# Attention, feed-forward and experts on one core: woven streams shifted by a level, q's transposes copied by VectorE, first expert summed without weights

**Trace summary.** One profiled execution on the slowest core, in us unless ns is written; L12 is line 12 of the kernel. 1 busy time (PEld: TensorE's weight loads), 2 busy tenths in 40 slices (PEclk: granted clock), 3 DMA queues, 4 the chain that ended last, 5 costly groups with the idle time before them and its releaser, 6 DMA issues.

```text
span 2938.8 us, 49949 instructions
## 1 busy us (share of the span) xinstructions
PE 2448.5 (83%) x22046; PEld 2160.4 (74%) x22046; DVE 1618.7 (55%) x2473; ACT 900.9 (31%) x1421; POOL 258.0 (9%) x199
## 2 busy tenths in 40 slices
PE   1365355455477999998999999999999999999999
PEld 1254344344375888866998999899999999999998
DVE  7877877878757988865333333333333333333333
ACT  3143133224227988871112111211111111111111
POOL 0000000000004666550000000000000000000000
PEclk8566666666668999999999999999999999999999
DMA  2001101201115000001000000000000000000001
GB/s 73 4 34 58 44 16 58 79 2 58 37 51 174 1 1 1 1 22 43 1 22 22 2 21 22 22 1 22 22 22 1 22 22 22 1 22 22 1 11 54
DMA packets 62279, 82.02 MB, mean 28 GB/s; under 512 B 27504, under 2 KB 44144, under 8 KB 62064
## 3 DMA queue, kind: packets, MB, share of 16 engines
q1 hardware_dynamic: 62064, 78.83, 8.3%
HBM read 64.67 MB, written 14.16 MB: 27 GB/s over the span
## 4 chain that ended last, share of the span: by engine, by line
PE 68%; DVE 2%; ACT 1%; issue 1%; DMA 1%; POOL 0%; SPq 0%; ACTq 0%; DVEq 0%; POOLq 0%
PE bank L801 22%; PE bank L803 22%; PE bank L802 22%; PE bank L355 1%; DVE KQ L425 0%; PE bank L391 0%; PE bank L368 0%; PE bank L406 0%; DMA Wg<-in_moe_w_gate 0%; POOL gl L937 0%; DVE W L425 0%; ACT AT L616 0%; PE bank L307 0%; PE bank L408 0%; DMA entry<-in_moe_w_out 0%
## 5 line engine op out<-in xcount | busy, mean ns | idle before, releaser
L1114 ACT ACTIVATE Hh<-bank 128x512 fp32r<-128x512 f32 x384 | 229.7, 598 | 1314.9 <-PE bank L803 1314.9
L1076 DVE SCALAR_TENSOR_TENSOR Hl<-bank,Hh 128x512 fp32r<-128x512 f32 x384 | 265.6, 692 | 520.5 <-ACT Hh L1114 520.2
L1082 DVE SCALAR_TENSOR_TENSOR acc<-bank,Pw,acc 128x384 f32<-128x384 f32 x384 | 237.2, 618 | 506.6 <-PE bank L803 506.6
L803 PE MATMUL bank<-W2h,Hl 128*128 128x384 f32 x1536 | 514.1, 335 | 0.0
L801 PE MATMUL bank<-W2h,Hh 128*128 128x384 f32 x1536 | 514.0, 335 | 0.0
L802 PE MATMUL bank<-W2l,Hh 128*128 128x384 f32 x1536 | 513.6, 334 | 0.0
L803 PE MATMUL bank<-x_rest,W1l 128*128 128x512 f32 x960 | 374.8, 390 | 0.0
L802 PE MATMUL bank<-x_rest,W1h 128*128 128x512 f32 x960 | 374.6, 390 | 0.0
L801 PE MATMUL bank<-x_rest,W1h 128*128 128x512 f32 x960 | 373.9, 389 | 0.0
L801 PEld LDWEIGHTS bank<-W2h,Hh 128*128 128x128 f32 x1536 | 288.3, 188 | 3.1
L802 PEld LDWEIGHTS bank<-W2l,Hh 128*128 128x128 f32 x1536 | 288.3, 188 | 3.1
(11 more groups left out here) (160 smaller groups left out, 3610.1 us busy)
## 6 DMA issues: line engine op xcount, KB each, us to landing
entry<-in_moe_w SPq DMA_DIRECT2D x32, 768.0 KB, 5.5
x_rest<-x_store SPq DMA_DIRECT2D x10, 768.0 KB, 8.0
entry<-in_a_re SPq DMA_DIRECT2D x8, 576.0 KB, 3.9
entry<-in_a_im SPq DMA_DIRECT2D x8, 576.0 KB, 5.0
entry<-in_q SPq DMA_DIRECT2D x8, 576.0 KB, 6.6
K<-in_k SPq DMA_DIRECT2D x8, 576.0 KB, 7.7
Vs<-in_v SPq DMA_DIRECT2D x8, 576.0 KB, 6.2
x_store<-yh SPq DMA_DIRECT2D x16, 288.0 KB, 3.4
```

The costliest lines, as they stand in the source:

```text
L803: return pe.matmul(out, al, bh, start=False, stop=last)
L1076: ve.scalar_tensor_tensor(out=Hl[hb][:, f, :], in0=bank[f][:, :], scalar=0.0, in1=Hh[hb][:, f, :].bitcast(F32), op0=ALU.max, op1=ALU.subtr ...
L1082: ve.scalar_tensor_tensor(out=row, in0=bank[4 + t][:, 0:D], scalar=Pw[:, n * PT + t, e:e + 1], in1=row, op0=ALU.mult, op1=ALU.add).then_in ...
L1114: ac.activation(Hh[hb][:, f, :], bank[f][:, :], ACT.Relu).then_inc(A.sem, A.tick("hidden_high", u, n, f))
```

**Old kernel.**

| what | us |
|---|---|
| median of three runs | 2941.44 (2940.82 to 2942.5) |
| profiled execution: time / span | 2940.09 / 2938.8 |
| busy over the span: TensorE matmul / VectorE / ScalarE / GpSimd | 2448.5 / 1618.7 / 900.9 / 258.0 |
| 0 to 900 us: TensorE's transposes (L307) waited for VectorE's q and k (QK) | 110.9 in 8 waits |
| the same, prefixes of segments (L332, EX) and segment products (L324, PG) | 81.3 and 69.4, 8 waits each |
| TensorE's idle time before the first column sum of the balancing (L1017, at 1334.80) | 8.72 |

**Reference program.**

```python
# attention: B=4, H=8, S=768, D=48; state D x D, per-channel complex decay
scale = np.minimum(mag, 0.999) / (mag + 1e-06)      # mag = |a|
for t in range(S):
    new_re = ar * S_re - ai * S_im
    new_im = ar * S_im + ai * S_re
    S_re, S_im = new_re + k[t] v[t]^T, new_im
    y[t] = q[t] @ S_re
x = y as 3072 tokens x 384
# feed forward: 384 -> 2048 -> 384, g = P(h) / (Q(h) + 1e-6), a cubic over a quadratic
x = g(x @ w_in) @ w_out
# experts: E=8, 384 -> 1024 -> 384, every token through every expert
P = exp(x @ w_gate - max)
for _ in range(8):
    P /= P.sum(1, keepdims=True) + 1e-09
    P /= P.sum(0, keepdims=True) + 1e-09
    P *= N / E
out = sum over e of P[:, e:e+1] * (relu(x @ w1[e]) @ w2[e])
```

**Change tried.** Attention: `woven` takes its side streams in a given order with their steps. TensorE's `natural` begins a step later, and VectorE's `tail` a step later; the tail goes ahead of `natural`, one part a step, with an output part in one piece. VectorE copies q's six transposed groups out of PSUM instead of ScalarE. Experts: the maximum goes through two TensorE instructions (a transpose and a spread) and VectorE instead of GpSimd; the first expert's outputs are summed without the weights P and multiplied by them in half 2; the balancing steps follow every second group from group 4 on; the accumulator is no longer cleared.

```diff
-WEAVE_TAIL = (2, 2, 1, 1, 1, 1, 1, 1, 1, 1, 1)
+WEAVE_TAIL = (1,)
+LATER = (0,)
...
-def woven(main, natural, tail):
+def woven(main, *others):
 
     for k, _ in enumerate(main):
-        for steps, other in ((WEAVE_NATURAL, natural), (WEAVE_TAIL, tail)):
+        for other, steps in others:
             for _ in range(steps[min(k, len(steps) - 1)]):
                 next(other, None)
...
 # TensorE, attention
-                pe.wait_ge(A.sem, A.at(*TURNS[turn_at[name] - 2]))
+                before = TURNS[turn_at[name] - 2]
+                by = V if before[0] == "component" and GROUPS[before[2]][0] == "q" else A
+                pe.wait_ge(by.sem, by.at(*before))
...
-                        if c % 2:
-                            if c == c0 + n_c - 1:
-                                ins.then_inc(T.sem, T.tick("y", u, i))
-                            yield
+                    ins.then_inc(T.sem, T.tick("y", u, i))
                     yield
...
-                woven(unit(u), natural(u + 1) if u + 1 < NU else iter(()), tail(u - 1) if u else iter(()))
+                woven(unit(u), (tail(u - 1) if u else iter(()), WEAVE_TAIL), (natural(u + 1) if u + 1 < NU else iter(()), LATER + WEAVE_NATURAL))
...
 # VectorE, attention
                 tt(KP[:, :, 1, :], nat(K[:, :]), nat(im), ALU.mult, "k_turned", u)
                 yield
+                yield
+                for i in range(6):
+                    ve.wait_ge(T.sem, T.at("turned", u, "q", i))
+                    copy(four_steps(QT[u % 2], i), turn_bank("component", u, 6 + i)[0:HD2, :].rearrange("p (t n) -> p n t", t=4),
+                         "component", u, 6 + i)
+                    if i % 3 == 2:
+                        yield
...
-                woven(unit(u), natural(u + 1) if u + 1 < NU else iter(()), tail(u - 1) if u else iter(()))
+                woven(unit(u), (tail(u - 1) if u else iter(()), LATER + WEAVE_TAIL), (natural(u + 1) if u + 1 < NU else iter(()), WEAVE_NATURAL))
...
 # experts
+        FIRST_SUM, EVERY = 4, 2
+        def sum_after(g):
+
+            step, off = divmod(g - FIRST_SUM, EVERY)
+            return step if off == 0 and 0 <= step < SINKHORN else None
...
+            def between(g):
+                if g == 0:
+                    pe.wait_ge(V.sem, V.at("row_max"))
+                    pe.matmul(bank[6][0:1, 0:P], small[:, 7:8], ident[:, :], is_transpose=True, start=True, stop=True).then_inc(
+                        T.sem, T.tick("max_turned"))
+                if g == 1:
+                    pe.wait_ge(V.sem, V.at("max"))
+                    pe.matmul(bank[6][:, P:P + 1], ones[0:1, :], small[0:1, 8:9], start=True, stop=True).then_inc(T.sem, T.tick("max_spread"))
+                if sum_after(g) is not None:
+                    pe.wait_ge(V.sem, V.at("column_sums", sum_after(g)))
+                    pe.matmul(bank[7][:, 256:256 + E], ones[:, :], colv[:, :], start=True, stop=True).then_inc(
+                        T.sem, T.tick("column_sums", sum_after(g)))
...
-                            ve.scalar_tensor_tensor(out=row, in0=bank[4 + t][:, 0:D], scalar=Pw[:, n * PT + t, e:e + 1], in1=row,
-                                                    op0=ALU.mult, op1=ALU.add).then_inc(V.sem, V.tick("added", u, n, t))
+                            if u == 0:
+                                ve.tensor_copy(row, down_bank(u, n, t)[:, 0:D]).then_inc(V.sem, V.tick("added", u, n, t))
+                            elif u == 1:
+                                ve.tensor_tensor(row, down_bank(u, n, t)[:, 0:D], row, ALU.add).then_inc(V.sem, V.tick("added", u, n, t))
+                            else:
+                                if u == 2:
+                                    ve.tensor_scalar(row, row, Pw[:, n * PT + t, 0:1], None, ALU.mult).then_inc(V.sem, V.tick("weighted", n, t))
+                                    ve.wait_ge(V.sem, V.at("weighted", n, t))
+                                ve.scalar_tensor_tensor(out=row, in0=down_bank(u, n, t)[:, 0:D], scalar=Pw[:, n * PT + t, e:e + 1], in1=row,
+                                                        op0=ALU.mult, op1=ALU.add).then_inc(V.sem, V.tick("added", u, n, t))
...
-            po.partition_all_reduce(small[:, 8:9], small[:, 7:8], P, bass.bass_isa.ReduceOp.max).then_inc(G.sem, G.tick("max"))
```

More of the change, by code:

```diff
@@ L84, in at @@
         return self.table.get(name, self.step) if self.table else self.step
-def woven(main, natural, tail):
+def woven(main, *others):
     for k, _ in enumerate(main):
-        for steps, other in ((WEAVE_NATURAL, natural), (WEAVE_TAIL, tail)):
+        for other, steps in others:
             for _ in range(steps[min(k, len(steps) - 1)]):
                 next(other, None)
-    for other in (natural, tail):
+    for other, _ in others:
         for _ in other:
@@ L345, in unit @@
                 pe.wait_ge(A.sem, A.at("component", u, N_G - 1))
+                pe.wait_ge(V.sem, V.at("component", u, 11))
                 nb = 0
@@ L393, in tail @@
                     ins.then_inc(T.sem, T.tick("chunk_state", u, c))
-                    if c % 2:
+                    if c % 2 or c == NCH - 2:
                         yield
@@ L583, in tail @@
                     settle()
-                    if c % 2:
+                    if c % 2 or c == NCH - 2:
                         yield
                 for g, c0, n_c, i in Y_PARTS:
-                    for _ in range(n_c // 2):
-                        yield
                     rows, cols, n = slice(0, 64 + HD), slice(c0 * CH, (c0 + n_c) * CH), n_c * CH
@@ L655, in natural @@
                     yield
[L656 to L660, removed]
+                yield
+                yield
+                for i in range(6):
+                    take_turned(u, "k", i)
+                    if i % 3 == 2:
+                        yield
             def take_turned(u, name, i):
@@ L705, in scalar_attention @@
             for u in range(NU):
-                woven(unit(u), natural(u + 1) if u + 1 < NU else iter(()), tail(u - 1) if u else iter(()))
+                woven(unit(u), (tail(u - 1) if u else iter(()), WEAVE_TAIL), (natural(u + 1) if u + 1 < NU else iter(()), WEAVE_NATURAL))
             for _ in tail(NU - 1):
@@ L985, in tile_of, with down_bank @@
             return u * NTT + n
+        def down_bank(u, n, t):
+            return bank[4 + ((n * PT + t) % 3 if u == 0 else t)]
+        FIRST_SUM, EVERY = 4, 2
+        def sum_after(g):
+            step, off = divmod(g - FIRST_SUM, EVERY)
+            return step if off == 0 and 0 <= step < SINKHORN else None
         def tensor_experts():
@@ L996, in tensor_experts @@
             ins.then_inc(T.sem, T.tick("logits_turned"))
-            balanced = 0
+            def between(g):
[10 more added lines that the diff above has]
+                        T.sem, T.tick("column_sums", sum_after(g)))
+            group = 0
             for u in range(HALVES):
@@ L1014, in tensor_experts @@
                             ins.then_inc(T.sem, T.tick("up", u, n, f))
[L1015 to L1019, removed]
+                            between(group)
+                            group += 1
                     else:
@@ L1023, in tensor_experts @@
                             ts = slice(t * P, (t + 1) * P)
-                            if u or n:
+                            if u == 0:
+                                if n * PT + t >= 3:
+                                    pe.wait_ge(V.sem, V.at("added", 0, *divmod(n * PT + t - 3, PT)))
+                                elif t == 2:
+                                    pe.wait_ge(A.sem, A.at("exponential"))
+                            elif u == 1 and n == 0:
+                                if t < 3:
+                                    pe.wait_ge(V.sem, V.at("added", 0, NTT - 1, t + 1))
+                                else:
+                                    pe.wait_ge(V.sem, V.at("balanced"))
+                            else:
                                 pe.wait_ge(V.sem, V.at("added", *divmod(tile_of(u, n) - 1, NTT), t))
-                            elif t == 3:
-                                pe.wait_ge(V.sem, V.at("balanced"))
                             for f in range(NFH):
-                                ins = three(bank[4 + t][:, 0:D], Hh[hb][:, f, ts], Hl[hb][:, f, ts], W2h[i][:, f, :], W2l[i][:, f, :],
+                                ins = three(down_bank(u, n, t)[:, 0:D], Hh[hb][:, f, ts], Hl[hb][:, f, ts], W2h[i][:, f, :], W2l[i][:, f, :],
                                             f == 0, f == NFH - 1)
                             ins.then_inc(T.sem, T.tick("down", u, n, t))
+                            between(group)
+                            group += 1
         def vector_experts():
@@ L1048, in balance @@
                 ve.reduce_max(small[:, 7:8], lg, AX_X).then_inc(V.sem, V.tick("row_max"))
+                yield
+                ve.wait_ge(T.sem, T.at("max_turned"))
```

(18 more changed lines are left out.)

**After the run.** The edit saved 1.5% of the run time.

The changed kernel takes 2898.38 us (median of four runs, 2894.41 to 2900.73) against 2941.73 (four runs too) before: ratio 0.9851, 95% interval 0.9834 to 0.9868. That is 43 us less. The profiled execution took 2897.64 us, its span is 2896.3 us. Attention ends about 25 us earlier (the last output part starts at 847.9 us, where it was 873.0), the feed forward takes 436 us in both, and the experts give the rest.

The account below looks back on a forecast made before the run. The prediction took VectorE to set the pace in attention, though not full, with gaps from TensorE's in-order stream. From 2941 us it took 45 for attention and 14 for the experts, giving 2882 us, range 2838 to 2922.

Parts of the forecast that it names:

- the shift of both engines closes about 10 us of them a unit: Attention: TensorE's preparation and VectorE's tail one level later close about 10 us of VectorE's gaps in each unit.
- step 3: Attention: letting VectorE's tail come one level after TensorE's helps close the gaps; no separate size given.
- q's copies on VectorE cost 3.5 us a unit: Attention: VectorE takes over six 96x512 copies a unit, at an estimated 583 ns each, costing 3.5 us a unit.
- the prediction's sum for attention: Attention: gaps closed less copies, net 6 us in each of seven or eight units, 45 us less.
- The experts' start gives 14 us: Start of the experts: TensorE gets back 14.7 us of waits nearly whole, counted as 14 us.
- The risk: Attention, ends of levels: q copies and lumpier output parts add 10 us a unit, about 3005 us; slower given 0.08.

**Why the prediction was right, and where a term was missing.**

The measured time, 2898 us, lies 43 us below the time before and inside the predicted 2838 to 2922 us, 16 us above the predicted 2882. The experts give 17 of the 43 us, attention 26. The main cause of the gain in attention is one that was forecast: TensorE's preparation of the next unit starts one level later, so its stream, which goes in order, is held for less time by products that VectorE has yet to make. Put alone into the old attention, with the new experts, this step brought the kernel from 2924.05 to 2885.4 us; TensorE then stood 30.0 us at the transposes of q and k instead of 97.8, and seven gaps on VectorE behind the segment products, 27.6 us, were gone. With everything else of the change in place but not this step, the kernel takes 2924.05 us, as much as with only the experts changed.

From the runs the time can be followed part by part (each line adds one part to the line above):

| kernel | us | step |
|---|---|---|
| before | 2941 | |
| experts changed | 2924.05 | -17 |
| and TensorE's preparation a level later | 2885.4 | -39 |
| and, on all three engines, the tail ahead of the preparation, one part a level, outputs in one piece | 2846.4 | -39 |
| and q's copies on VectorE | 2871.85 | +25 |
| and VectorE's tail a level later (the change as made) | 2898.38 | +27 |

Added in the other order, the later tail costs 18.5 us (2846.4 to 2864.94) and the copies 33.4 (2864.94 to 2898.38). The steps of the prediction, one by one:

1. *VectorE sets the pace in attention, its gaps come from TensorE's order, and the shift of both engines closes about 10 us of them a unit, 70 to 80 in all.* The mechanism is right. The gaps that the two new orders close are worth 78 us (2924.05 to 2846.4), but that this is the forecast size is luck: TensorE's step gave 39 of them, and the other 39 came with the tail's new order, in which the prediction saw only a risk; VectorE's half of the shift cost time (step 3). In the old order VectorE asked for the first chunk state already in the first level. With TensorE's step alone its waits for states took 45.7 us (37.4 and 8.3); with the new order only the last unit's are left (6.3 and 2.2).

2. *q's copies on VectorE cost 3.5 us a unit, 28 in all.* Right: 25 us with VectorE's tail at TensorE's level, 33 with it a level later. 48 copies of 681 ns are 32.7 us, where the prediction took ScalarE's 583 ns, and VectorE was busy 30 us more. ScalarE had room: it was busy 224 us of 780. The Trainium skill, "VectorE: DVE Perf Modes", section "The TRN2 errata", gives for an instruction out of PSUM 120 cycles and, without a faster mode, one an element at 0.96 GHz on VectorE, and 172 and one an element at 1.2 GHz on ScalarE: an estimate of 658 and 570 ns for 512 elements. The trace agrees within 4%.

3. *VectorE's tail a level later is part of the gain.* Wrong, and this is the step that failed: it costs 18.5 to 26.5 us. TensorE's chunk states alternate between two PSUM banks, so its third state waits until VectorE has taken the first. With VectorE a level behind, TensorE stood 40 us for states (21.6 and 18.9) and 29 for low output parts (28.7), and since the next blocks lie behind these in its stream, VectorE waited 58.8 us for small blocks. With the tail at TensorE's own level TensorE's waits for states are gone and VectorE waits 32.7 us. With this term the prediction's sum for attention would have been 45 - 26.5 = 18.5 us; measured were 25.7.

4. *The experts' start gives 14 us.* Nearly right: 17 us, with the new attention and with the old. TensorE had waited 13.9 us for column sums, 8.7 of them for the first, which hung on GpSimd's maximum; no such wait is left. Over the whole of the experts TensorE's idle time fell from 19.6 us (1629 less 1609.4 busy) to 5.1 (1612 less 1606.9), which is 14.5 of the 17. The other 2.5 us are shorter busy time. They fit the granted clock, which was 0.70 for 16 us and 0.93 for 28 there, and is 0.95 in the 36 us of the stretch now, but no run tested this by itself. Summing the first expert without weights, and weighting it in the third half, brought TensorE no new wait.

5. *The risk: lumpier output parts and q's copies hold both engines at the ends of the levels, 3005 us.* It did not come. The output parts in one piece were part of the tail's new order, which gained 39 us as a whole.

The runs settle the size and the four parts in attention, up to the 8 us by which the later tail and the copies depend on each other. Within the second part it stays open how much is the tail's place ahead of the preparation, how much one part a level (with the last chunk state as a part of its own), and how much the outputs in one piece: they were changed together.

**What to carry to other kernels.**

When two engines take woven streams in order, give the one that consumes a product an item of its own work between, so that it asks a step later than the producer makes it; but in this kernel that paid only on the side that waited. A consumer that is put later also frees its buffers later: with two banks, the producer met that wait after two parts, and its next work stood behind it. And work that is moved to the engine that sets the pace costs its full length (here 0.68 us a copy, 25 to 33 us in all) even where the engine shows gaps.

**What was not expected of the hardware.**

Nothing that the rows do not explain by waits and durations. One reading is worth keeping: TensorE's mean granted clock in attention lay between 0.61 and 0.66 of full speed in all the kernels, 0.65 where attention was longest (782 us, with only the experts changed) and 0.63 where it was shortest (704 us, with q's copies on ScalarE and VectorE's tail at TensorE's level). So the 78 us between these two are not the clock's; the order of the waits decided them.
